# Three reorderings in a fused attention, soft-mixture and routed-expert kernel

**Profile.** The page is one execution under the profiler, slowest core; times in us unless marked ns, Lnnn a source line. Parts: engine busy times, 40 slices in busy tenths (PEclk is TensorE's granted clock), DMA queues, the critical chain, the costliest instruction groups (busy, mean ns, idle before and its releaser), DMA issues.

```text
span 422.9 us, 10028 instructions
## 1 busy us (share of the span) xinstructions
PE 391.4 (93%) x3632; PEld 302.7 (72%) x3633; DVE 260.9 (62%) x485; ACT 137.4 (32%) x307; POOL 148.6 (35%) x169
## 2 busy tenths in 40 slices
PE   7879997699888967999999999999999999999994
PEld 6668785573326534778888888888888888888883
DVE  1579998750102880796786667756686567866630
ACT  4789997331002100322222221322222221322220
POOL 3255542404000005023553346433553355433221
PEclk9999999999999988999999999999999999999999
DMA  8989996999999999767777511100111011111110
GB/s 276 362 289 394 390 272 200 392 361 428 431 425 428 423 431 389 272 223 235 251 266 230 201 53 51 51 28 28 53 50 45 10 53 51 50 30 28 53 52 6
DMA packets 31954, 87.32 MB, mean 206 GB/s; under 512 B 6252, under 2 KB 15020, under 8 KB 29868
## 3 DMA queue, kind: packets, MB, share of 16 engines
q1 hardware_dynamic: 27740, 76.66, 49.3%
q0 software_dynamic: 4032, 9.55, 6.9%
q10 hardware_dynamic: 144, 0.59, 0.3%
HBM read 77.27 MB, written 10.04 MB: 206 GB/s over the span
## 4 chain that ended last, share of the span: by engine, by line
PE 74%; DMA 14%; DVE 4%; issue 4%; ACT 3%; SPq 1%; POOL 0%; DVEq 0%; POOLq 0%
PE bank L953 49%; DMA arena<-in_moe_w 12%; PE hid L947 4%; PE hid L841 3%; PE hid L628 2%; DMA arena<-in_x 2%; PE bank L859 2%; PE bank L658 2%; PE bank L652 1%; PE bank L694 1%; PE bank L672 1%; PE hid L641 1%; ACT arena L1033 1%; PE bank L787 1%; PE bank L679 1%
## 5 line engine op out<-in xcount | busy, mean ns | idle before, releaser
L562 POOL DMA_INDIRECT out<-z,rows_to x36 | 50.1, 1392 | 120.7 <-DVE z L1505 87.6
L953 PE MATMUL bank<-parts,z 128*128 128x256 f32 x360 | 82.1, 379 | 0.0
L1155 ACT ACTIVATE z<-bank 128x256 f32<-128x256 f32 x72 | 27.7, 385 | 143.3 <-PE bank L953 143.3
L953 PEld LDWEIGHTS bank<-parts,z 128*128 128x128 f32 x360 | 67.1, 190 | 8.4
L953 PE MATMUL bank<-arena,extra 128*128 x288 | 65.3, 380 | 0.5 <-DVE z L1505 0.5
L953 PEld LDWEIGHTS bank<-arena,extra 128*128 128x128 f32 x288 | 53.8, 190 | 9.1 <-issue 1.2
L1505 DVE TENSOR_TENSOR z<-z,bank 128x256 f32<-128x256 f32 x72 | 30.0, 418 | 46.0 <-ACT z L1155 29.1
L953 PE MATMUL bank<-parts,extra 128*128 128x256 f32 x216 | 51.0, 379 | 0.0
L535 POOL DMA_INDIRECT z<-token_rows,rows_from x32 | 40.7, 1271 | 18.8 <-POOL rows_from L542 12.5
L953 PEld LDWEIGHTS bank<-parts,extra 128*128 128x128 f32 x216 | 41.0, 190 | 5.6
L953 PE MATMUL bank<-arena,z 128*128 x144 | 35.8, 391 | 0.0
(11 more groups left out here) (233 smaller groups left out, 541.5 us busy)
## 6 DMA issues: line engine op xcount, KB each, us to landing
arena<-in_moe_w SPq DMA_DIRECT2D x17, 2048.0 KB, 13.5
arena<-in_moe_w SPq DMA_DIRECT2D x28, 512.0 KB, 8.6
parts<-in_moe_w SPq DMA_DIRECT2D x5, 2048.0 KB, 14.0
arena<-in_x SPq DMA_DIRECT2D x6, 1024.0 KB, 8.4
extra<-in_moe_w SPq DMA_DIRECT2D x4, 512.0 KB, 11.6
arena<-in_moe_w SPq DMA_DIRECT2D x2, 1024.0 KB, 12.6
parts<-in_moe_w SPq DMA_DIRECT2D x1, 1536.0 KB, 11.4
arena<-in_x SPq DMA_DIRECT2D x2, 512.0 KB, 5.2
```

What stands on the lines that cost most here:

```text
L562: e.indirect_dma_start(out, bass.IndirectOffsetOnAxis(ap=rows_to[:, 2 * q + d:2 * q + d + 1], axis=0), ysb[q][d], None, bounds_check=last_ ...
L953: mm = e.matmul(to, left[:, c, :], right(c), start=(c == 0 and not add), stop=(c == 3), skip_group_check=True)
L1155: e.activation((y11, y12, y22, y21)[k], z_out[1 - q], ACT.Copy).then_inc(copies, 1)
```

**Old kernel.**

| | us |
|---|---|
| median of 3 runs | 422.59 |
| lowest, highest | 421.57, 425.57 |
| the profiled execution's own time | 424.97 |
| span of the profiled execution | 422.9 |
| TensorE busy (share of the span) | 391.4 (93%) |
| VectorE busy | 260.9 (62%) |
| GpSimd busy | 148.6 (35%) |
| ScalarE busy | 137.4 (32%) |

**Task.**

```python
scores = scale * np.matmul(x, state.transpose(0, 1, 3, 2))        # softmax -> xread = a @ state
scores2 = scale * np.matmul(state, x.transpose(0, 1, 3, 2))       # softmax -> sread = a2 @ x
attn = np.concatenate([xread, sread], axis=2)                     # as rows: 4352 x 512
...
logits = x @ phi                                                  # 4352 x 32
d = softmax(logits, axis=0); slot_input = d.T @ x
h = np.maximum(slot_input[e] @ w1[e], 0.0); slot_out[e] = h @ w2[e]
x = softmax(logits, axis=1) @ slot_out
...
e_idx = np.argmax(x @ w_gate, axis=1)
h = np.maximum(x[mask] @ w1[e], 0.0)                              # mask: the rows with e_idx == e
out[mask] = gate_w[mask, None] * eom[mask, e, None] * (h @ w2[e])
```

**Patch.**

`read_logits` goes ahead of `logits_across` in the last step on TensorE, and ScalarE's copy that feeds it (now `keep_reads(1)`) goes ahead of that step's other copies. The row code is no longer multiplied into the lane one-hot by VectorE (34 instructions with a comparison and a product, now a comparison alone); GpSimd multiplies it into the tile one-hot, in one instruction that waits for the one-hot, and the sort waits for this product. The sort stands after the fourth gate unit instead of the fifth.

```diff
--- before.py
+++ after.py
@@ -110,8 +110,9 @@
         hTm = z1[:, 0:2080]
         gAll = z1[:, 0:NE * GW]
         gNow = [z1[:, NE * GW + GW * q:NE * GW + GW * (q + 1)] for q in range(2)]
-        lane_row = slot(LANES)[:, 0:NT * P // 2].bitcast(BF16).rearrange("p (t l) -> p t l", t=NT)
-        tile_hot = slot(LANES)[:, 2176:2176 + NT * ST].bitcast(BF16).rearrange("p (t s) -> p t s", t=NT)
+        lane_hot = slot(LANES)[:, 0:NT * P // 2].bitcast(BF16).rearrange("p (t l) -> p t l", t=NT)
+        tile_hot, tile_row = [slot(LANES)[:, 2176 + 832 * i:2176 + 832 * i + NT * ST].bitcast(BF16)
+                              .rearrange("p (t s) -> p t s", t=NT) for i in range(2)]
 
         z2 = sb("z2", [P, 2560])
         state_rows = z2[:, 0:1024]
@@ -525,6 +526,11 @@
             e.wait_ge(sit_psum, 1)
             e.memset(hTm, 0.0).then_inc(ht_zero, 1)
 
+            e.wait_ge(id_ready, 2)
+            e.wait_ge(tiles_ready, 1)
+            e.tensor_tensor(tile_row, tile_hot, code[:, :].bitcast(F32).unsqueeze(2).to_broadcast([P, NT, 2 * ST]),
+                            ALU.mult).then_inc(tiles_ready, 1)
+
 
             e.wait_ge(sidx_ready, 1)
             e.wait_ge(table_out, 16 * 2)
@@ -743,10 +749,10 @@
                     turn_a(k - 3, 1)
                 if scored and k > 1:
                     scores(k - 1)
+                if k == STEPS - 1:
+                    read_logits()
                 if last:
                     logits_across(k - 3)
-                if k == STEPS - 1:
-                    read_logits()
                 if k == 2:
                     e.wait_ge(pre_copied, 4)
                 if turned:
@@ -907,10 +913,10 @@
 
             def sort_rows():
 
-                e.wait_ge(tiles_ready, 1)
+                e.wait_ge(tiles_ready, 2)
                 for t in range(NT):
                     e.wait_ge(lane_ready, t + 1)
-                    mm = e.matmul(pT[:, 0:2 * ST], lane_row[:, t, :], tile_hot[:, t, :], start=(t == 0), stop=(t == NT - 1))
+                    mm = e.matmul(pT[:, 0:2 * ST], lane_hot[:, t, :], tile_row[:, t, :], start=(t == 0), stop=(t == NT - 1))
                 mm.then_inc(sort_psum, 1)
 
             e.wait_ge(l2_copied, 2)
@@ -1012,6 +1018,12 @@
                 e.activation(state_by_row[:, :, 8 * q:8 * q + 8], (pE, pR)[q][:, :].rearrange("p (t c) -> p c t", t=8),
                              ACT.Copy, scale=SCALE).then_inc(pre_copied, 1)
 
+            def keep_reads(q):
+
+                e.wait_ge(srt_psum, q + 1)
+                e.activation(srT[:, q, :, :].rearrange("p g (b n) -> p b g n", b=4),
+                             pX[q][:, :].rearrange("p (b g n) -> p b g n", b=4, g=G), ACT.Copy).then_inc(srt_copied, 1)
+
             def exp_tokens(b, i):
                 e.wait_ge(sub_done, 2 * b + i + 1)
                 e.activation(ew[i], ew[i], ACT.Exp).then_inc(ew_ready, 1)
@@ -1038,6 +1050,8 @@
                     for i in range(2):
                         e.activation(pcat[:, :, i, :], pPhi[i][:, 0:NB * NS].rearrange("p (b e) -> p b e", b=NB),
                                      ACT.Copy, scale=1.0 / SCALE).then_inc(pre_copied, 1)
+                if k == STEPS - 1:
+                    keep_reads(1)
                 if 0 <= k - 3 < NB:
                     b = k - 3
                     e.wait_ge(at_psum, 2 * b + 2)
@@ -1068,13 +1082,8 @@
                         if b >= 1:
                             e.wait_ge(r_psum, m - 1)
                         e.activation(sT[i], pS[i][:, :], ACT.Copy).then_inc(st_copied, 1)
-                if k in (NB, STEPS - 1):
-
-                    q = int(k > NB)
-                    e.wait_ge(srt_psum, q + 1)
-                    e.activation(srT[:, q, :, :].rearrange("p g (b n) -> p b g n", b=4),
-                                 pX[q][:, :].rearrange("p (b g n) -> p b g n", b=4, g=G),
-                                 ACT.Copy).then_inc(srt_copied, 1)
+                if k == NB:
+                    keep_reads(0)
                 if k == STEPS - 1:
                     keep_across(k - 3)
 
@@ -1334,7 +1343,6 @@
                 e.tensor_copy(g2bd[32 * q:32 * q + 32, q, :], pL[32 * q:32 * q + 32, 0:2 * NE]).then_inc(g2_ready, 1)
 
             e.wait_ge(l2_copied, 2)
-            code_f = code[:, :].bitcast(F32)
             lgate, lout = l2[:, :, 0:NE], l2[:, :, NE:2 * NE]
 
             def wide(a):
@@ -1417,7 +1425,7 @@
             e.tensor_tensor(tile_hot, lane[:, 0:2 * ST].unsqueeze(1).to_broadcast([P, NT, 2 * ST]),
                             dtile[:, :].unsqueeze(2).to_broadcast([P, NT, 2 * ST]), ALU.is_equal).then_inc(tiles_ready, 1)
             for t in range(NT):
-                e.tensor_scalar(lane_row[:, t, :], lane[:, :], dlane[:, t:t + 1], code_f[:, t:t + 1], ALU.is_equal, ALU.mult)\
+                e.tensor_scalar(lane_hot[:, t, :], lane[:, :], dlane[:, t:t + 1], None, ALU.is_equal)\
                  .then_inc(lane_ready, 1)
 
             e.wait_ge(sort_psum, 1)
@@ -1550,7 +1558,7 @@
 
 
 WARM = 12
-SORT_AFTER = 4
+SORT_AFTER = 3
 FIRST = J * (NB - 1)
 THIRD = [(NB * J, NT), (0, NB * J // 2), (NB * J // 2, NB * J)]
 LOOPS = (LIVE - 5) // 2
```

**Forecast.** The prediction took the DMA's weight stream to bound the kernel. Loads issued earlier after the attention gave 0.6 us less and the sort nothing, for 422.0 us, range 420.3 to 424.0, with a chance of 0.93 for within 1%.

**After the run.** The kernel now needs 0.75% more time.

The changed kernel took 427.88 us (median of 20 runs) beside 424.50 us of the kernel before (20 runs); the ratio is 1.0075, with a 95% interval of 1.0052 to 1.0098. So the change costs about 3.2 us (0.0075 x 424.5). The ratio leaves out three runs of the changed kernel that were in a slower state, the longest of them 671.52 us. The median of 422.59 us known at first came from 3 runs and lay a little low. The profiled execution after took 426.64 us, with a span of 424.6 us instead of 422.9.

The account below looks back on a forecast made before the run.

Parts of the forecast that it names:

- only what moves the weight stream counts: Whole kernel: DMA sets the time, with weights at 414 to 437 GB/s from 93 to 162 us; only opening the stream earlier counts.
- the two loads that wait for the first mixture product: SyncE's two loads at 87.79 us, at the stream's one visible hole (243 GB/s, 87 to 90 us); predicted some 0.6 us sooner.
- The last load is issued 1 to 4 us later, still behind 4.9 us of transfer: Last first-layer load: fifth gate unit waits behind the sort, so issue slips 1 to 4 us, covered by the load ahead.
- the zero for the sort: Sort and comparisons: predicted to bring nothing, since the sixth gate unit waits for its weights until 156.79 us anyway.
- the empty queue: Last loads: if VectorE's comparisons hold up GpSimd's product and the sort ends after 159 us, no loads are queued; about 424.5 us.
- the comparisons might get faster: VectorE's 34 comparisons, ending at 156.0 us before: with one operation each they may end two or three microseconds sooner.
- The turn of the logits 0.6 us sooner: End of attention: read logits fill TensorE's wait before 78.79 us, so the last batch's logits are turned some 0.6 us sooner.
- 0.5 us later, into a queue that still has work: Loads that wait for the last batch's logits: issued about 0.5 us later, while earlier loads are still queued.

**Why the prediction was wrong.**

The main cause of the slowdown: the sort now stands ahead of the fifth gate unit, whose end releases the last first-layer load, and the weight stream, which sets the time of this stretch, runs dry before that load is issued: 9 GB/s from 160 to 162 us, where the kernel before moved 424. With that load moved to a slot that is free early, and the rest of the change kept, the kernel took 425.99 us, and the ratio fell from 1.0075 to 1.0027, while the sort ended as late. By these ratios the late last load costs about 2.0 us (0.0048 x 424.5). With the sort back behind the fifth unit it took 425.78 us (1.0034).

The rest probably comes from the read logits put first. By themselves they measured 1.0025 (0.9994 to 1.0055), and with the old order of the logits besides the early slot the kernel took 423.28 us, a ratio of 0.9987 (0.9953 to 1.0021) instead of 1.0027 (0.9999 to 1.0055). That is 1.1 to 1.7 us (0.0025 x 424.5 and 0.0040 x 424.5), but neither figure is clear of noise, and the way by which this order costs is open.

- **That only what moves the weight stream counts was right.** The changed kernel's loop began 2.0 us later after a hole in the stream, and 1.7 us of that were left at its end. A kernel with the late sort and the low clock, but with the last load in a slot free early and the logits in the old order, lost nothing that can be measured. It was also right that the two loads that wait for the first mixture product open the stream: in all eight traces the core's transfers reached 40 MB in all 28.2 to 28.5 us after these two were issued.
- **"The last load is issued 1 to 4 us later, still behind 4.9 us of transfer" failed, and with it the zero for the sort.** It was issued 6.8 us later (161.12 instead of 154.34 us), when the load ahead of it had landed and the stream stood at 9 GB/s. Both ends of the estimate were off. The fifth gate unit had to wait for a sort that ended at 157.84 us, and then took 3.27 us, most of it at a clock of 0.50, where it had taken 2.71. And the load ahead, alone in the queue, was through near 159 us (the window from 158 to 160 us falls to 246 GB/s) instead of 161.6, so that its transfer gave less cover than reckoned. Part of the 6.8 us lies ahead of the sort: TensorE ran at half clock from 134 to 140 us in this execution, and the comparisons began 1.5 us later, counted from the two loads behind the attention, than before. In the two kernels with the same sort and the early slot the fifth unit still ended 12.0 and 12.3 us after the load ahead was issued, against 6.7 us before and 13.4 us in the changed kernel, so the delay was above 1 to 4 us there too (5.3 and 5.7 us). I had named the empty queue as the way to lose, at 424.5 us, and asked for a sort that ends after 159 us; it took less than that.
- **That the comparisons might get faster was right for each, and wrong for the sum.** Of 34, the median fell from 295 to 236 ns, but one lasted 3008 ns, as long as GpSimd's product of 3.07 us beside it, and the series took 8.37 instead of 7.63 us. I had only asked whether VectorE would hold up GpSimd; it was the other way round. With the sort behind the fifth unit this delay made no hole.
- **"The turn of the logits 0.6 us sooner" failed.** The read logits do fill the wait of 0.69 us ahead of the last batch's logits. But in the new order TensorE waits 0.25 us for the copy of the state reads, and 0.37 us ahead of the turn for ScalarE's copy of the last batch's logits, which the read logits had covered before. That leaves less than 0.1 us. And I had read the gap of 0.85 us inside the read logits as part of their length, which would move along with them. It is tied to a place in TensorE's instruction stream, and the work that arrived there earlier mostly found it longer: 0.85, 1.13 and 1.40 us in three traces with the old order, 1.04, 1.56, 1.63 and 1.90 us in four with the new one. Counted from the attention's last transposes, the turn began after 2.91, 3.19 and 3.62 us in the old order, 3.07, 3.66, 3.85 and 3.94 us in the new one; the two groups overlap, and less the gap both come to 2.0 to 2.3 us. The loads at 87.11 instead of 87.79 us prove no gain, since that run's attention had ended 0.84 us earlier.
- **"0.5 us later, into a queue that still has work" failed, but at no price that the traces show.** The load that waits for the last batch's logits waited 3.2 us in the three traces with the old order, and 4.6 (the changed kernel), 5.2, 5.4 and 5.4 us in the four with the new one. In the last three of these the stream fell to 264 to 274 GB/s from 82 to 84 us; the kernel before moved 467 there, and the changed kernel's own trace shows 393. But the next two loads go out only 7.1 us or more after this one, whose transfer takes about 4.9 us (an estimate: 2.1 MB at 430 GB/s), and the stream's place behind them is the same with the dip and without.
- **The range and the chances.** The change is within 1%, as I held likeliest, but on the slow side; the range's upper end of 424.0 us lay below the median of the kernel before in 20 runs, 424.5 us, since I had centred it on three runs.

Open remain by what way the read logits cost, if they do, how the loss at the sort divides between the new order (alone 1.0028, 1.0000 to 1.0056) and GpSimd's product, and whether the longer gap makes TensorE's half clock at 81 to 89 us more likely: it came with both orders (mean granted clock from 80 to 94 us: 1.00, 0.88, 0.88 in the old, 1.00, 0.88, 0.88, 0.76 in the new).

**What to carry to other kernels.**

Where a stretch is bound by a stream of loads, look at every piece of work whose end releases a load, and ask of a reordering not only what it brings forward but which release it pushes back, and what else is in the queue at that time. Give the last loads a slot that is free early, or issue them ahead of the work that may wait; then a late sort need not cost: here the early slot took back about 2.0 of the 3.2 us. A dip in the stream is not yet a loss: ask whether the next release comes late enough to swallow it. And before counting an idle gap as part of the work around it, find out what it belongs to: a gap that comes after a fixed number of instructions stays at its place in the stream when the work moves.

**What the hardware showed that was not expected.**

- A GpSimd elementwise product of 128 x 1632 bf16 stopped VectorE for its whole length: in each of the four traces with this product (the changed kernel and three variants) one comparison of 34 lasted 3006 to 3008 ns, the median one 235 or 236 ns, and the product 3.07 us; in the four traces without it the longest took 299 ns. The Trainium skill says as much in "SBUF — State Buffer", section "SBUF: two separate sides": the two engines share a port pair, and a GpSimd operation and a VectorE operation of certain kinds (in a two-port mode, or with two SBUF inputs) hold it as an exclusive lock for the whole instruction. The traces agree in the length of the stop; which of these kinds the comparison is, they do not show.
- TensorE stood still for 0.85 to 1.90 us inside a run of tiny matmuls, after 28 rows or, with 16 rows fewer ahead of it, after 44; 58 rows added 70 us ahead made it leave the spot. The Trainium skill, "Runtime: NRT & Kernel Launch", section "Instruction fetch mechanics", says that instructions are fetched in blocks of 256 and that crossing a block's boundary is mostly hidden. A fixed place fits that; hidden it was not, in all seven traces without the added rows. That the gap is a fetch is inferred, no trace shows the fetch itself.
- TensorE's granted clock fell to 0.50 (1.2 GHz) while it idled 4.91 us ahead of the sort, and stayed there through 5.30 us of sort that trickled in at the pace of the comparisons and most of the fifth unit. With the order alone changed, TensorE had idled only 0.55 us ahead of the sort, and the clock fell all the same, to 0.52 from 155 to 156 us, 3 us into a sort that took 7.48 us.
